# Loading each head's q and k rows onto 128 partitions with two DMAs of 64 rows in place of one DMA of 128 rows

**Profiler page.** One profiled execution on the slowest core, in us unless ns is written; L12 is line 12 of the kernel. 1 busy time (PEld: TensorE's weight loads), 2 busy tenths in 40 slices (PEclk: granted clock), 3 DMA queues, 4 the chain that ended last, 5 costly groups with the idle time before them and its releaser, 6 DMA issues.

```text
span 746.9 us, 12543 instructions
## 1 busy us (share of the span) xinstructions
PE 710.7 (95%) x4248; PEld 660.0 (88%) x4248; DVE 399.9 (54%) x702; ACT 319.4 (43%) x763; POOL 253.8 (34%) x284
## 2 busy tenths in 40 slices
PE   2799999999889799999999999999999999999998
PEld 2689888888878698989898999989999999899996
DVE  8899999999947665454635356503213123032120
ACT  1898998898854343242423234312112121121111
POOL 7767779898868643615011100000000000000000
PEclk9999999999999999999999999999999999999999
DMA  5487777678565321720000031010010000100101
GB/s 156 134 231 201 209 188 202 182 203 222 147 132 117 86 57 29 176 79 1 1 1 0 1 113 57 1 42 1 1 43 1 15 28 1 42 0 0 42 0 42
DMA packets 57718, 59.47 MB, mean 80 GB/s; under 512 B 23060, under 2 KB 44692, under 8 KB 57652
## 3 DMA queue, kind: packets, MB, share of 16 engines
q1 hardware_dynamic: 57684, 59.02, 29.3%
HBM read 44.15 MB, written 10.10 MB: 73 GB/s over the span
## 4 chain that ended last, share of the span: by engine, by line
PE 76%; DVE 10%; issue 4%; ACT 3%; POOL 3%; DMA 2%; SPq 1%; DVEq 0%; POOLq 0%; ACTq 0%
PE ps L674 10%; PE ps L673 10%; PE ps L672 10%; PE ps L590 5%; PE ps L592 4%; PE ps L591 4%; PE ps L517 4%; PE ps L519 4%; PE ps L518 4%; PE ps L483 3%; PE ps L688 3%; PE ps L689 3%; PE ps L687 3%; DVE nmax L1082 2%; DVE q_a L1075 2%
## 5 line engine op out<-in xcount | busy, mean ns | idle before, releaser
L674 PE MATMUL ps<-x_lo,w_hi 128*128 (+1 forms) x432 | 144.4, 334 | 0.0
L672 PE MATMUL ps<-x_hi,w_hi 128*128 128x384 f32 x432 | 144.3, 334 | 0.0
L673 PE MATMUL ps<-x_hi,w_lo 128*128 128x384 f32 x432 | 144.3, 334 | 0.0
L867 ACT ACTIVATE probs<-ps,nmax 128x576 f32<-128x576 f32 (+4 forms) x160 | 82.9, 537 | 14.8 <-DVE nmax L1082 14.8
L483 PE MATMUL ps<-ident,probs 128*128 128x128 f32 x480 | 75.7, 282 | 10.5 <-DVE pt_lo L1089 7.7
L1089 DVE TENSOR_TENSOR pt_lo<-ps,pt_hi 128x512 fp32r<-128x512 f32 (+1 forms) x128 | 78.3, 653 | 13.4 <-ACT pt_hi L877 10.3
L672 PEld LDWEIGHTS ps<-x_hi,w_hi 128*128 128x128 f32 x432 | 81.1, 188 | 0.2
L673 PEld LDWEIGHTS ps<-x_hi,w_lo 128*128 128x128 f32 x432 | 81.1, 188 | 0.2
L674 PEld LDWEIGHTS ps<-x_lo,w_hi 128*128 128x128 f32 x432 | 81.1, 188 | 0.0
L465 PE MATMUL ps<-k_a,q_a 128*128 128x288 f32 (+2 forms) x192 | 63.1, 336 | 15.1 <-DVE rinvT L1108 13.5
L877 ACT ACTIVATE pt_hi<-ps 128x512 fp32r<-128x512 f32 (+1 forms) x128 | 69.7, 573 | 17.1 <-PE ps L483 15.1
(11 more groups left out here) (100 smaller groups left out, 1430.7 us busy)
## 6 DMA issues: line engine op xcount, KB each, us to landing
qk_raw<-in_qk_dram SPq DMA_DIRECT2D x32, 576.0 KB, 4.6
xT<-halves SPq DMA_DIRECT2D x32, 144.0 KB, 2.4
xb_dram<-halves SPq DMA_DIRECT2D x32, 144.0 KB, 2.4
xb<-xb_dram SPq DMA_DIRECT2D x24, 192.0 KB, 3.7
rinvB<-rsum_dram SPq DMA_DIRECT2D x24, 192.0 KB, 4.6
stage<-in_moe_w_dram SPq DMA_DIRECT2D x18, 256.0 KB, 4.4
out_dram<-stage SPq DMA_DIRECT2D x18, 256.0 KB, 2.0
v_raw<-in_v_dram SPq DMA_DIRECT2D x32, 128.0 KB, 3.6
```

Of the source, the lines that this page charges most:

```text
L672: pe.matmul(dst, w_hi[f][:, i, c, :], x2_hi[par][:, c, :], start=(c == 0), stop=False)
L673: pe.matmul(dst, w_lo[f][:, i, c, :], x2_hi[par][:, c, :], start=False, stop=False)
L674: mm = pe.matmul(dst, w_hi[f][:, i, c, :], x2_lo[:, c, bass.ds(g * GT, GT)], start=False, stop=(c == KC - 1))
L867: act.activation(dst, SCORES[c], ACT.Exp, bias=nmax[par][:, c:c + 1], accum_out=sums_all[:, c, bass.ds(t, 1)]).then_inc(exp_done, 1)
```

**Starting point.**

| what | value |
|---|---|
| median of three runs | 750.85 us (748.73 to 751.20) |
| the profiled execution's own time | 748.73 us |
| its span in the profile | 746.9 us |
| TensorE matmul busy | 710.7 us (95%) |
| VectorE / ScalarE / GpSimd busy | 399.9 / 319.4 / 253.8 us |
| q and k loads | 32 DMAs of 576 KB, median 4.6 us from issue to landing |
| bytes moved by DMA | 59.47 MB in 57,718 packets |

**Reference program.**

```python
# q, k, v: (4, 8, 576, 64); s: (4, 8, 576)
scores = matmul(q, k.T) / sqrt(64)
cum = cumsum(maximum(s, 0), -1)
scores = where(causal, -1e9, scores + minimum(-(cum[:, None] - cum[None, :]), 0))
attn = softmax(scores)
x = matmul(attn, v)                 # per head; then reshaped to (2304, 512)
# layer 1: h = x @ w_in; solu = h * softmax(h); normalized over 1024, times g_ln; @ w_out
# layer 2: h = max(x @ w1, x @ w2, x @ w3); @ w_out
```

**Patch.** The host array holds each head's 64 rows once, and the kernel issues two DMAs a head, one for partitions 0 to 63 and one for 64 to 127, both reading the same rows of HBM. Each adds 16 to the same semaphore, so GpSimd waits for 32 a head where it waited for 16. The bytes written to the chip's buffers are the same.

```diff
 def attention_and_mlp(...):
     HEADS, D, _, S = qkT.shape
-    D //= 2
...
             def load_qk(h, par):
                 rows = qkT[bass.ds(h, 1)].rearrange("a d i s -> (a d) (i s)")
-                sp.dma_start(qk_raw[par][:, :, :].rearrange("p i s -> p (i s)"), rows).then_inc(qk_loaded[par], 16)
+                for copy in range(2):
+                    dst = qk_raw[par][D * copy:D * (copy + 1), :, :].rearrange("p i s -> p (i s)")
+                    sp.dma_start(dst, rows).then_inc(qk_loaded[par], 16)
...
             def qk_high(t, par, known):
-                pool.wait_ge(qk_loaded[par], (t - par) * 8 + 16)
+                pool.wait_ge(qk_loaded[par], (t - par) * 16 + 32)
...
     laid["qk"] = _np.stack([...q and k, transposed...], axis=2)
-    laid["qk"] = _np.concatenate([laid["qk"], laid["qk"]], axis=1)
```

**Outcome.** Run time went up by 0.6%.

The changed kernel takes 754.79 us, the median of 8 runs (752.67 to 758.63), against 750.17 us for the kernel before in 8 runs (748.24 to 753.48). The ratio is 1.006, with a 95% interval of 1.0035 to 1.0085: a small loss of about 4.6 us, clear of the spread. All 25 runs of the changed kernel on record have a median of 754.85 us (751.10 to 759.34). The profiled execution took 754.38 us, with a span of 752.6 us.

What follows compares the result with a forecast made beforehand. The prediction took TensorE to bound the kernel, at 95% of the span. Its terms, 0.4 + 0.5 + 0.3, about 1.2 us on a median of 750.85, gave 752.0 us, with a range of 749.6 to 754.8 us.

Steps and rivals of the forecast that it cites:

- the pair lands 0 to 0.4 us later: Each head's q and k loads: second half issued 0.4 us later but half as long to move, so landing 0 to 0.4 us later.
- in the steady slots the change costs nothing: Steady attention slots: the added issues come out of SyncE's 1.85 us waits for ScalarE's copy, so they cost nothing.
- The term for the issues: SyncE's queue: 32 added issues of 0.35 to 0.54 us each, some 13 us in all.
- 0.4 us at the start: Start of the kernel: TensorE waits for head 2, whose load comes after one more issue, about 0.4 us.
- 0.5 us near 180 us: Near 180 us, full queue after four stored-value loads: the extra issue delays the bias rows TensorE awaits, about 0.5 us.
- 0.3 us in the slots after that: Slots following the one near 180 us: perhaps as much delay again, entered in the sum as 0.3 us.
- within 0.3%: Outcome case for the whole kernel: time within 0.3% of the kernel before, chance 0.60.
- Slower by over 0.3%: Outcome case for the whole kernel: slower than the kernel before by over 0.3%, chance 0.30.
- The strongest way to a slower kernel: Attention: queueing lands pairs 1 us later, GpSimd and q's low part run late, 0.2 us in 32 slots, about 757 us.

**Why the time rose although the bytes stayed the same.**

**The main cause is the width of each DMA.** The change replaced one DMA over 128 partitions by two, one writing only partitions 0 to 63 and the other only 64 to 127. Such a DMA of 288 KB took 4.6 us to land, as long as the old one of 576 KB. When the changed kernel's two DMAs wrote the even and the odd partitions instead, with the same rows read, the same count of issues and the same packets, they landed in 3.4 us each and the kernel took 748.37 us, against 754.79 us in the changed kernel and about 750.2 us before. (That kernel computes other numbers, since each row's copies lie side by side; one that keeps the right pairing, with even and odd partitions filled from a host array with every row twice, took 748.29 us.) Two half-width DMAs that read different rows took 757.71 us, so reading the same rows twice is not the cause. The half-width packets held the DMA engines for 33.4% of the span; the even and odd ones for 29.5%, and the old single load for 29.3%.

The loss of 0.6% agrees with the advice; whether the halves moved one after the other is shown by no run here, and two DMAs at full reach had no loss (748.29 and 749.24 us).

**How it reached the end.** SyncE's one queue carries, in each slot, the pair for q and k, then the v rows, then four rows of bias sums. The bias rows landed later: from 30 to 190 us their median from issue to the last update of their semaphore in the trace was 3.6 us, against 3.0 us before and 2.5 us with the DMAs over even and odd partitions. TensorE's waits for them grew from 1.1 us to 3.4 us, and to 5.3 us with one of 1.9 us that the profile names after ScalarE but that ended with their landing. With even and odd partitions these waits were 0.7 us. GpSimd's waits for q and k grew too, from 3.8 to 10.5 us, but it works on the head after the one whose scores TensorE forms: in the slot where it waited longest, until 44.09 us, TensorE used parts made by 39.5 us. Whether its lateness also delayed later loads, by freeing the buffers late, no run separates. Near 180 us the stretch from the loads of stored values to the landing of the bias rows took 189.45 - 179.77 = 9.68 us where it took 185.39 - 176.97 = 8.42, 1.3 us more. In all, the first matmul of the next layer came 4.0 us later (221.1 against 217.1 us). The rest of the 5.7 us between the two spans, 1.7 us, arose behind the attention. There TensorE waited 2.1 us for GpSimd's normalization in the changed kernel's profiled execution and 0.6 us before. Nothing ties it to the width: the kernel with half-width DMAs from different rows waited 0.7 us there, and needed 271.8 us from that matmul to the first of the last product, as the kernel before did with 271.9 us.

**The step that failed: the pair lands 0 to 0.4 us later, and in the steady slots the change costs nothing.** The prediction took a DMA of half the bytes to need half the time to move, so that the pair would end about where the single one did. It comes out so, and better, for DMAs that reach all partitions: there each took 3.4 us, and with 0.53 us between the two issues the pair was, by these medians, complete about 3.9 us after the first issue, sooner than the single load's 4.6. For the halves written here it did not hold. Each took 4.6 us, so the pair was complete about 0.55 + 4.6 = 5.2 us after its first issue, 0.6 us later than the single load, and it occupied the DMA engines 1.0 us more a head, which what was queued behind it also felt (v rows 4.2 us in place of 3.6, bias rows 3.6 in place of 3.0). The prediction priced the bias rows near 180 us only; in the steady slots it looked at SyncE's slack and at q and k, and the cost there was about 2.8 us.

**The term for the issues was mis-sized, and harmless.** Some 13 us of further issuing on SyncE was forecast. A 64-row DMA took 0.546 us to issue and not the 0.366 us of the 128-row one, so it was 64 x 0.546 - 32 x 0.366 = 23 us. SyncE's waits shrank from 51.8 to 34.8 us, so most of it came out of slack, as the prediction said. With the same issues at full reach (0.532 us each) the kernel took 748.29 us, so this cost did not reach the end.

**The places of the sum.** The sum was 0.4 us at the start, 0.5 us near 180 us and 0.3 us in the slots after that. The 0.4 us at the start, for one more issue before head 2's load, did not come: GpSimd had head 2 at 19.18 us, against 19.48 before. Near 180 us 1.3 us was measured. The steady slots, forecast at nothing, gave the larger part, about 2.8 us (the seven transposes before the stretch near 180 us end at 175.73 us, against 172.92 before).

**The time and the side.** The prediction was 752.0 us, a rise of 1.2 us, and held "within 0.3%" for the likeliest case. The measured rise was 4.6 us. The range went up to 754.8 us, so the median of 754.79 lies inside it by 0.01 us; that is luck. The terms of the sum met 1.3 us of the loss at most, the larger part came from slots priced at nothing, and the median of all 25 runs, 754.85 us, lies just outside. "Slower by over 0.3%", which came, had a chance of 0.30 against 0.60 for "within 0.3%". The strongest way to a slower kernel was named as loads landing late, so that GpSimd and with it q's low part runs late in each slot, at 757 us. The first half of it came. The second was not what TensorE waited for where the trace can be followed: it waited for the bias rows behind those loads. The trace of the kernel before already had TensorE waiting twice for bias rows (1.1 us) and GpSimd four times for q and k (3.8 us) between 30 and 190 us, so there were slots without slack for a later landing, and the slower side deserved the larger chance.

**What to carry to other kernels.**

When a load is split, look at which partitions each piece reaches, not only at its bytes: pieces that cover one half of the partitions were slower here than pieces over all of them, though they ran side by side in the same queue. Before taking a later landing as free, look in the trace before for waits on that load and on all that stands behind it in the same queue; even a few short ones say that it stands at the edge. And when a wait is put down to an engine, see whether the work waited for belongs to the same head: here the named engine was not the one that held TensorE up. Read, too, the DMA engines' share beside the bytes: a share that rises at the same megabytes tells that the packets got slower, which no count of bytes or issues shows.

**What was not expected of the hardware.**

- Splitting a load in two at full reach was slightly faster than the single DMA: 748.37 us against 750.36 with even and odd partitions (ratio 0.9978, 0.9966 to 0.9989), and GpSimd's waits for q and k between 30 and 190 us fell from 3.8 to 0.8 us. The Trainium skill, "SBUF — State Buffer", section "Can I just issue two DMAs to hit both halves?", says that the only way to reach all ports is one transfer spanning all 128 partitions. The two DMAs of 64 interleaved partitions, each landing in 3.4 us, span the range without filling it and were not slow.
- A q and k DMA of 64 rows held SyncE for 0.52 to 0.55 us to issue (medians), one of 128 rows for 0.34 to 0.37 us, although the latter has twice as many rows. The runs do not tell why.
- TensorE's granted clock fell near the start in both kernels with half-width loads and not in the others. In the changed kernel it was 0.50 from 20 to 22 us, the lower of the two levels (1.2 GHz), where the kernel before had 1.00, after TensorE had been busy for only 2.25 of the 4 us from 16 to 20. It had little weight there: the seven transposes that closed this slot started at 23.32 us, and at 23.63 us before, and the changed kernel was still 0.3 us ahead at 30 us (29.96 against 30.27). With half-width DMAs from different rows it was 0.81 from 20 to 30 us and 0.85 from 30 to 40 us, and what that cost was not measured.
